# A fused attention and MLP kernel: sums and operands of the second batch's channel stage made during the first batch, and VectorE's order at the passage changed

**Profile.** How to read it: one execution, slowest core, us unless ns; L and a number is a source line. 1 busy time by engine, 2 the same in 40 slices (tenths; PEclk the granted TensorE clock), 3 DMA queues, 4 the chain that set the end, 5 groups by cost and what they waited for, 6 DMA issues and landing times.

```text
span 641.8 us, 11816 instructions
## 1 busy us (share of the span) xinstructions
PE 629.2 (98%) x3570; PEld 565.8 (88%) x3570; DVE 455.8 (71%) x858; ACT 326.1 (51%) x713; POOL 369.9 (58%) x342
## 2 busy tenths in 40 slices
PE   7999999999999999999999999999999899999998
PEld 3899999999999989998899988888888688888986
DVE  6899999999999728346464896755557987555535
ACT  4888888888889725113442356322234323332210
POOL 6676889999988327300010554865567757555630
DMA  6957668668654115200000110311111051211002
GB/s 187 309 167 215 184 171 225 186 183 199 161 157 120 44 43 185 96 0 1 2 0 1 66 66 2 132 66 65 65 66 66 17 213 66 68 65 65 1 1 98
DMA packets 29838, 64.59 MB, mean 101 GB/s; under 512 B 4520, under 2 KB 14504, under 8 KB 29800
## 3 DMA queue, kind: packets, MB, share of 16 engines
q1 hardware_dynamic: 28296, 58.62, 30.5%
q0 software_dynamic: 1344, 5.51, 3.0%
q10 hardware_dynamic: 160, 0.00, 0.0%
HBM read 48.62 MB, written 4.67 MB: 83 GB/s over the span
## 4 chain that ended last, share of the span: by engine, by line
PE 86%; DVE 7%; DMA 2%; issue 2%; POOL 1%; ACT 1%; SPq 1%; DVEq 0%; ACTq 0%; POOLq 0%
PE bank L737 19%; PE bank L738 18%; PE bank L739 18%; PE bank L788 10%; PE bank L802 5%; PE bank L804 5%; PE bank L756 5%; PE bank L757 5%; DVE BL L1466 2%; DMA qk_raw<-kkT 1%; PE bank L763 1%; DMA v_raw<-v 1%; DVE bn L1403 1%; DVE gate L1620 1%; PE bank L929 1%
## 5 line engine op out<-in xcount | busy, mean ns | idle before, releaser
L1365 DVE SCALAR_TENSOR_TENSOR PTl<-bank,PTh 128x384 fp32r<-128x384 f32 x192 | 97.9, 551 | 7.0 <-ACT PTh L1094 6.0
L1350 DVE TENSOR_SCALAR_CACHE_REDUCE negated<-bank 128x768 bf16<-128x768 f32 x96 | 91.9, 958 | 13.4 <-PE bank L757 10.2
L1094 ACT ACTIVATE PTh<-bank 128x384 fp32r<-128x384 f32 x192 | 84.1, 492 | 18.1 <-PE bank L788 17.1
L1099 ACT ACTIVATE Pe<-bank,neg_max 128x768 f32<-128x768 f32 x96 | 87.1, 907 | 5.1 <-DVE negated L1350 4.9
L788 PE MATMUL bank<-cst,Pe 128*128 128x128 f32 x576 | 81.0, 276 | 0.9 <-DVE PTl L1365 0.9
L737 PE MATMUL bank<-BH,W1H 128*128 128x384 f32 x224 | 76.2, 340 | 3.9 <-DVE C11s L1497 2.0
L788 PEld LDWEIGHTS bank<-cst,Pe 128*128 128x128 f32 x576 | 66.0, 140 | 12.1 <-DVE PTl L1365 3.4
L737 PE MATMUL bank<-W2H,Hh 128*128 128x512 f32 (+1 forms) x194 | 76.3, 393 | 0.4 <-DVE Hl L1503 0.4
L738 PE MATMUL bank<-W2L,Hh 128*128 128x512 f32 (+1 forms) x194 | 76.2, 393 | 0.0
L739 PE MATMUL bank<-W2H,Hl 128*128 128x512 f32 (+1 forms) x194 | 75.9, 391 | 0.0
L739 PE MATMUL bank<-BH,W1L 128*128 128x384 f32 x224 | 75.4, 337 | 0.0
(11 more groups left out here) (161 smaller groups left out, 1466.7 us busy)
## 6 DMA issues: line engine op xcount, KB each, us to landing
w_pair<-w_ch SPq DMA_DIRECT2D x16, 1024.0 KB, 5.0
q_raw<-qqT SPq DMA_DIRECT2D x16, 384.0 KB, 3.3
k_raw<-kkT SPq DMA_DIRECT2D x16, 384.0 KB, 3.9
v_raw<-v SPq DMA_DIRECT2D x16, 192.0 KB, 2.8
Xun<-OT SPq DMA_DIRECT2D x32, 96.0 KB, 2.8
Rden<-rden_rows SPq DMA_DIRECT2D x16, 192.0 KB, 3.8
qk_raw<-qqT SPq DMA_DIRECT2D x15, 192.0 KB, 3.2
qk_raw<-kkT SPq DMA_DIRECT2D x15, 192.0 KB, 3.5
```

Of the source, the lines that this page charges most:

```text
L1099: nc.scalar.activation(Pe[n % 2][:, :].rearrange("p (c n) -> p c n", c=2), bank[:, 2 * (n % 2):2 * (n % 2) + 2, 0:C], ACT.Exp, bias=neg_ma ...
L1350: nc.vector.tensor_scalar(halves(negated[:, :]), bank[:, 2 * (n % 2):2 * (n % 2) + 2, 0:C], -SCALE, NO_MATCH, ALU.mult, ALU.min, accum_out ...
L1365: nc.vector.scalar_tensor_tensor(out=PTl[m][part], in0=pt(n, j).rearrange("p (k q) -> p k q", k=HC), scalar=EVERY_KEY, in1=f32(PTh[m][part ...
```

**Starting point.**

| what | value |
| --- | --- |
| measured, median of 3 | 645.49 us (643.07 to 645.61) |
| the profiled execution | 643.63 us, span 641.8 us |
| TensorE busy, matmuls | 629.2 us, 98% of the span |
| VectorE, GpSimd, ScalarE busy | 71%, 58%, 51% |
| chain that ended last | TensorE 86%, VectorE 7% |
| one pair in the steady part, from the start of one copy of the first product (`P1s`) to the next | 15.67 us (438.87 to 454.54 us) |
| from the last such copy of pair 6 that waited for TensorE alone, to that of the second batch's third pair | 51.88 us for three pairs (485.90 to 537.78 us) |
| TensorE's granted clock | 1.00 in every stretch from 380 us on |

**Task.**

```python
attn_out = _attn_ref(q, k, v, proj)          # bucketed attention, 2 batches x 8 heads x 768 x 64
x = attn_out.transpose(0, 2, 1, 3).reshape(B, S, H * D)
x = _moe_ref(x, ...)                         # gated MLP with a spatial matmul
...
def _moe2_ref(x, g_ln, w_ch1, w_ch2):        # the stage that the change touches
    mu = np.mean(x, axis=-1, keepdims=True)
    var = np.mean((x - mu) ** 2, axis=-1, keepdims=True)
    xn = (x - mu) / np.sqrt(var + 1e-06) * g_ln          # 2 x 768 x 512
    ch = np.maximum(xn @ w_ch1, 0.0) @ w_ch2             # 512 -> 2048 -> 512
    return x + ch
```

**Patch.** The second batch gets two further sum buffers and high and low buffers of its own for operands 0 and 1. Its four sums are made by GpSimd in the first batch: one behind each of pairs 1, 2, 3 and 6. ScalarE makes the high parts of operands 0 and 1 behind pair 1, and GpSimd their low parts before pairs 2 and 3. VectorE's five other low parts are placed anew: 2 behind `U4s`, 3 behind `C22s` and its low part, 4 at the end of the last pair; 5 and 6 go into the first pair of the second batch, behind `C11s` and `U2s`, and the first final add goes behind `C11s` too.

```diff
+        Tlate = [put("Tlate0", [P, 2, C], F32)]
...
+        EARLY = 2
+        cursor[0] = base_late
+        BHlate, BLlate = ([put(f"{n}late{i}", [P, 2, C], F32R) for i in range(EARLY)] for n in ("BH", "BL"))
+        Tlate.append(put("Tlate1", [P, 2, C], F32))
...
+        def t_of(b, n):
+            return Tsum[n % 2] if b == 0 or n < 2 else Tlate[n - 2]
+        def operand_of(b, i):
+            return (BHlate[i], BLlate[i]) if b > 0 and i < EARLY else (BH[i], BL[i])
...
 # GpSimd
+            def early_low(i):
+                pool.wait_ge(b_hi, PRODUCTS + i + 1)
+                lo_of(BLlate[i][:, :, :], block_of(*T_BLOCK[i]), BHlate[i][:, :, :], b_lo)
...
             channel_pair(1, 1, 16)
+            t_sum_1(1)
+            early_low(0)
+            channel_pair(2, 0, 32)
+            t_sum_2(1)
+            early_low(1)
+            channel_pair(3, 1, 32)
+            t_sum_3(1)
...
                 channel_pair(g0 + NPR - 2, 0, 16 * (l0 + NPR // 2))
                 if b == 0:
-                    t_sums_12(1)
+                    t_sum_4(1)
                 channel_pair(g0 + NPR - 1, 1, 16 * (l0 + NPR // 2), more=b < B - 1)
-                if b == 0:
-                    t_sums_34(1)
...
 # ScalarE
                 channel_pair(b, g + 1, 1, 16 * (l + 2))
+                if b < B - 1:
+                    for i in range(EARLY):
+                        operand_hi(b + 1, i)
...
 # VectorE, channel_pair
                 if more:
                     w1_sum_1(g + 1, 1 - s, loads)
-                if adds:
-                    final_add(b - 1, 0)
...
                 add(C11s, s, 1, P1s)
+                if adds:
+                    operand_low(b, 5)
+                    final_add(b - 1, 0)
...
                 hidden_low(g, s, 0, 0, 0, C11s)
+                if adds:
+                    operand_low(b, 6)
...
                     w1_sum_4(g + 1, 1 - s)
-                if operands:
-                    for i in range(3):
-                        operand_low(b + 1, i)
                 if adds:
                     final_add(b - 1, 1)
                     final_add(b - 1, 2)
...
                 add(U4s, s, 3, U2s)
                 if operands:
-                    operand_low(b + 1, 3)
+                    for i in range(EARLY, 3):
+                        operand_low(b + 1, i)
...
                 hidden_low(g, s, 1, 1, 1, C22s)
+                if operands:
+                    for i in range(3, 4):
+                        operand_low(b + 1, i)
...
                 hidden_low(g, s, 3, 0, 1, C12s)
                 if operands:
-                    for i in range(4, PRODUCTS):
-                        operand_low(b + 1, i)
+                    operand_low(b + 1, 4)
```

More of the change, by code:

```diff
@@ L239, in bucket_attention_mlp_kernel @@
             "P1s", "U2s", "U3s", "U4s", "C11s", "C21s", "C22s", "C12s"))
+        Tlate = [put("Tlate0", [P, 2, C], F32)]
         assert cursor[0] <= end_a
+        EARLY = 2
+        cursor[0] = base_late
+        BHlate, BLlate = ([put(f"{n}late{i}", [P, 2, C], F32R) for i in range(EARLY)] for n in ("BH", "BL"))
+        Tlate.append(put("Tlate1", [P, 2, C], F32))
+        assert cursor[0] <= base_raw
         assert end_b <= nc.sbuf_usable_end, (end_b, nc.sbuf_usable_end)
@@ L634, in split_piece, with t_sum_1 @@
                     load_piece(n + 2)
-            def t_sums_12(b):
+            def t_sum_1(b):
                 pool.wait_ge(xn_copied, 2 * KD * (b + 1))
@@ L640, in t_sums_12, with t_sum_2, t_sum_3, t_sum_4 @@
                     pool.wait_ge(b_lo, PRODUCTS * b)
-                nc.gpsimd.tensor_tensor(Tsum[0][:, :, :], block_of(0, 1), block_of(0, 0), ALU.subtract).then_inc(t_sum, 1)
+                nc.gpsimd.tensor_tensor(t_of(b, 0)[:, :, :], block_of(0, 1), block_of(0, 0), ALU.subtract).then_inc(t_sum, 1)
+            def t_sum_2(b):
                 pool.wait_ge(t_sum, 4 * b + 1)
[L643 to L649, removed]
+                nc.gpsimd.tensor_tensor(t_of(b, 1)[:, :, :], block_of(1, 1), t_of(b, 0)[:, :, :], ALU.subtract).then_inc(t_sum, 1)
+            def t_sum_3(b):
+                if b == 0:
+                    pool.wait_ge(b_lo, 4)
+                nc.gpsimd.tensor_tensor(t_of(b, 2)[:, :, :], block_of(1, 1), block_of(0, 1), ALU.subtract).then_inc(t_sum, 1)
+            def t_sum_4(b):
+                pool.wait_ge(t_sum, 4 * b + 2)
+                nc.gpsimd.tensor_tensor(t_of(b, 3)[:, :, :], block_of(1, 0), t_of(b, 1)[:, :, :], ALU.subtract).then_inc(t_sum, 1)
+            def early_low(i):
+                pool.wait_ge(b_hi, PRODUCTS + i + 1)
+                lo_of(BLlate[i][:, :, :], block_of(*T_BLOCK[i]), BHlate[i][:, :, :], b_lo)
             def w2(g, s, loads):
@@ L712, in _ @@
                 split_piece(n)
-            t_sums_12(0)
-            t_sums_34(0)
+            t_sum_1(0)
+            t_sum_2(0)
+            t_sum_3(0)
+            t_sum_4(0)
             pool.wait_ge(s_mm, 2 * KU * B)
@@ L719, in _ @@
             channel_pair(1, 1, 16)
+            t_sum_1(1)
[5 more added lines that the diff above has]
+            t_sum_3(1)
             for b in range(B):
                 g0, l0 = NPR * b, NPR // 2 * b
-                with pool.Fori(1 - b, NPR // 2 - 1) as j:
+                with pool.Fori(2 * (1 - b), NPR // 2 - 1) as j:
                     for s in range(2):
@@ L931, in xn_transposes, with product @@
                 last.then_inc(xn_tr, 1)
-            def product(s, i, a):
+            def product(b, s, i, a):
+                high, low = operand_of(b, i)
                 for k in range(2):
@@ L937, in product @@
                     last = three(bank[:, H_BANK + (s + i) % 2, 0:C], W1H[s][:, cols], W1L[s][:, cols],
-                                 BH[i][:, k, :], BL[i][:, k, :], k == 0, k == 1)
+                                 high[:, k, :], low[:, k, :], k == 0, k == 1)
                 last.then_inc(p_mm, 1)
@@ L1013, in channel_pair @@
                     pe.wait_ge(b_lo, PRODUCTS * b + 1)
-                product(s, 0, 0)
+                product(b, s, 0, 0)
                 meanwhile(0)
@@ L1018, in channel_pair @@
                     pe.wait_ge(b_lo, PRODUCTS * b + 2)
-                product(s, 1, 1)
+                product(b, s, 1, 1)
                 meanwhile(1)
@@ L1024, in channel_pair @@
                     pe.wait_ge(b_lo, PRODUCTS * b + 3)
-                product(s, 2, 4)
+                product(b, s, 2, 4)
                 meanwhile(2)
@@ L1029, in channel_pair @@
                     pe.wait_ge(b_lo, PRODUCTS * b + 4)
-                product(s, 3, 3)
+                product(b, s, 3, 3)
                 meanwhile(3)
@@ L1035, in channel_pair @@
                     pe.wait_ge(b_lo, PRODUCTS * b + 5)
-                product(s, 4, 5)
+                product(b, s, 4, 5)
                 meanwhile(4)
@@ L1040, in channel_pair @@
                     pe.wait_ge(b_lo, PRODUCTS * b + 6)
-                product(s, 5, 2)
+                product(b, s, 5, 2)
                 meanwhile(5)
@@ L1045, in channel_pair @@
                     pe.wait_ge(b_lo, PRODUCTS * b + 7)
-                product(s, 6, 6)
+                product(b, s, 6, 6)
                 meanwhile(6)
@@ L1176, in operand_hi @@
             def operand_hi(b, i):
-                if b > 0:
+                if b > 0 and i >= EARLY:
                     act.wait_ge(p_mm, PRODUCTS * (NPR * b - 1) + i + 1)
@@ L1181, in operand_hi @@
                     act.wait_ge(t_sum, 4 * b + T_SUM[i] + 1)
-                    rounded(BH[i][:, :, :], Tsum[T_SUM[i] % 2][:, :, :], b_hi)
+                    rounded(operand_of(b, i)[0][:, :, :], t_of(b, T_SUM[i])[:, :, :], b_hi)
                 else:
-                    rounded(BH[i][:, :, :], block_of(*T_BLOCK[i]), b_hi)
+                    rounded(operand_of(b, i)[0][:, :, :], block_of(*T_BLOCK[i]), b_hi)
             def w1_high(g, s, i, loads):
@@ L1216, in channel_pair @@
                 prepare(0)
-                if operands:
-                    operand_hi(b + 1, 0)
                 act.wait_ge(added, START + 7 * g + 1)
@@ L1226, in channel_pair @@
                 if operands:
-                    operand_hi(b + 1, 1)
+                    operand_hi(b + 1, 2)
                 if not xns:
@@ L1231, in channel_pair @@
                 if operands:
-                    operand_hi(b + 1, 2)
                     operand_hi(b + 1, 3)
@@ L1461, in operand_low @@
                 dve.wait_ge(b_hi, PRODUCTS * b + i + 1)
+                high, low = operand_of(b, i)
                 if i in T_SUM:
-                    src = Tsum[T_SUM[i] % 2][:, :, :]
+                    src = t_of(b, T_SUM[i])[:, :, :]
                 else:
                     src = block_of(*T_BLOCK[i])
-                nc.vector.tensor_tensor(BL[i][:, :, :], src, f32(BH[i][:, :, :]), ALU.subtract).then_inc(b_lo, 1)
+                nc.vector.tensor_tensor(low[:, :, :], src, f32(high[:, :, :]), ALU.subtract).then_inc(b_lo, 1)
```

**After the run.** Faster: a run takes 0.58% less time than it did.

| | before | after |
| --- | --- | --- |
| median | 645.41 us (643.07 to 647.53) | 640.99 us (639.64 to 643.30) |
| ratio | 1 | 0.9942, 95% interval 0.9927 to 0.9956 |
| three pairs over the passage, from the `P1s` copy in the first batch's last pair | 51.88 us | 48.24 us |

By the ratio, the change made the kernel 0.58% faster, about 3.7 us; the two medians alone lie 4.4 us apart. The forecast gave a gain of over 0.5% a chance of 0.17; the interval reaches from 0.44% to 0.73%. The pairs are counted 0 to 15 from here on: 7 is the last of the first batch, 8 the first of the second. (Ahead of the prediction, the row of the table on three pairs begins with the copy in pair 7.)

What follows compares the result with a forecast made beforehand. The prediction took TensorE to bound the channel stage, with at most 4.9 us to win at the passage. Its sum was 645.49 - 1.5 = 644.0 us, range 641.8 to 645.9 us.

Steps and rivals of the forecast that it cites:

- The mark in the first batch's last pair: In the first batch's last pair, `C12s` should come about 1.5 us earlier, at a pair's 15.67 us behind the one before.
- The step that failed: From `C12s` of the last pair to `U4s` of the next, VectorE's work was to stay the same, 15.10 us.
- some tenths: At `U4s` of the next pair, gain of 1.5 us give or take some tenths, by VectorE's durations beside GpSimd.
- The loss that should stay: At the passage between the batches, about 3 us of loss were to stay, of at most 4.9 us to win.
- the three waits that the prediction named for TensorE: At the passage, for VectorE: 0.89 us for `U4s` in the last pair, 1.97 for `C11s`, 0.18 for `U4s` in the next.
- The first batch: GpSimd's four sums and two low parts fall into gaps of about 4.8 us a pair and should cost nothing.
- The wait for ScalarE's high part: Behind pair 1 GpSimd waits, weights come late, TensorE waits 2 to 3 us: 647 us; slower by over 0.5%: chance 0.05.

**Why the prediction was wrong.**

**The mark in the first batch's last pair: right.** The prediction said that taking two low parts off VectorE and putting the others behind `U4s` would bring `C12s` 1.5 us earlier. It came 1.49 us earlier: the stretch from `C12s` of the pair before to `C12s` of the last pair went from 17.19 to 15.70 us, a steady pair's time. With the two low parts put back on VectorE it was 16.35 us. Of the two reasons the first was enough: with the early sums, the early low parts and VectorE's old order it was 15.71 us, and with the early low parts taken away from that 16.92 us; with the new order alone it was 16.66 us.

**The step that failed: the time from `C12s` to `U4s` of the next pair.** The prediction counted VectorE's operations between these two marks, found the same ones before and after, and concluded that the stretch would stay at 15.10 us. It allowed "some tenths" for what GpSimd does beside them. It measured 12.84 us, 2.26 us less. The set of operations was indeed the same; their durations were not. The low parts of operands 4, 5 and 6 took 5.21 us from start to next start before and 3.53 us after, and `C12s` with two hidden low parts 2.54 and 1.98 us: 1.68 + 0.56 = 2.24 us of the 2.26. The trace before could have warned: there operand 6's low part alone took 2.04 us, and those of operands 0 and 1 took 1.81 us together.

**The main cause.** An operation of VectorE on two operands in SBUF lasts longer while GpSimd works, and the change lets VectorE meet less of GpSimd's work at the passage. A low part takes 0.94 to 0.95 us when GpSimd is idle and up to 2.05 us beside it; an add of this size that reads a bank takes 0.54 to 0.56 us either way. With GpSimd's work cut to 8 columns at the passage, and VectorE's work and order those of before, the stretch took 9.44 us (one execution, whose GpSimd leaves the other columns unmade). So 5.66 of the 15.10 us that the prediction took for VectorE's own work came from GpSimd working beside it, and the change won back 2.26 of them. Together with the 1.49 us of the last pair, and 0.11 us lost at the edges, this makes the 3.64 us by which the three pairs of the passage became shorter (51.88 to 48.24 us). Ahead of them in the first batch and behind them to the end the two traces differ by 0.01 and 0.08 us.

Where a hidden low part met one of GpSimd's sums, it ended just behind the sum: with the new order alone two sums ended at 502.99 and 505.12 us and two hidden low parts at 503.41 and 505.53 us, 0.42 and 0.41 us later; with the sums late it was 0.42 us (504.08 and 504.50 us). That looks like a wait for the end of GpSimd's operation, and not like a slower pace.

The Trainium skill, page "SBUF — State Buffer", section "Who interferes with whom", says that a VectorE instruction with two SBUF inputs contends with a GpSimd instruction that reads SBUF, that the lock on what they share is exclusive and issue order decides which of the two is blocked, and that a VectorE instruction with at most one SBUF input, outside the modes that use both ports, doesn't contend. The traces agree, in both directions: after the change a low part that started at 512.12 us together with GpSimd's took 0.95 us and GpSimd's took 2.11 us, against 1.27 to 1.29 us where it met no such operation of VectorE.

**No single part does it.** The change has three parts: GpSimd's four sums made early, two low parts made early on GpSimd, and VectorE's new order. The stretch from `C12s` to `U4s` took 15.10 us before and 12.84 us with all three. The early sums alone gave 14.55 us, the new order alone 15.39 us, these two without the early low parts 14.00 us, the sums and early low parts with the old order 14.41 us, and the new order and early low parts with late sums 14.50 us; the early low parts alone were not run. Sums made at the passage stretch the hidden low parts behind `C12s` (1.82 us in place of 0.56 us). With the old order the three low parts in a row take 5.09 us in place of 3.53, which is 1.56 of the 1.57 us that this order costs. That GpSimd gets its work done during the adds from the banks, when the low parts stand between these, is the likely reason, but no run shows it by itself. And if VectorE is late, GpSimd's weights begin closer behind `C12s` (0.13 us in place of 0.76 us). How much of the last point is chance of alignment was not tried.

**The loss that should stay.** The prediction left about 3 us at the passage. The three pairs took 48.24 us, 1.23 us above three steady pairs (47.01 us), and TensorE's one visible wait, for `U4s`, is 0.68 us. This is the same failed step: `U4s` came 2.26 us earlier than the count had it. Beside the three waits that the prediction named for TensorE, the trace before has a fourth, of 0.42 us for a hidden low part (at 503.25 us); after the change it is gone as well.

**The first batch: right.** GpSimd's added work was to fall into gaps and cost nothing. From the first pair's copy to the last pair's it took 105.58 us, against 105.57 us. The wait for ScalarE's high part, the way to a slower kernel, was there and took 0.67 us, off the path.

**What to carry to other kernels.**

A count of an engine's operations gives its time only if each keeps its duration. Before calling a stretch of VectorE fixed, compare the same operation's durations in the rows: where it takes 0.95 us in one place and 2.05 us in another, look at what GpSimd does in those places, and price the stretch at both. When VectorE bounds a passage, try moving GpSimd's work out of it and putting VectorE's two-operand work between adds that read the banks, and try them together; here the first alone won 0.80 us of the passage and the second alone 0.24 us, and both with two operations taken off VectorE 3.64 us.

**What the runs showed of the hardware that was not expected.**

With the sums late, TensorE waited 2.35 us for `U4s`, and its clock was then granted at 0.50, that is at 1.2 in place of 2.4 GHz, for about 3 us: product 5's matmuls came 0.32 us apart in place of 0.17 us. With the order alone it waited 2.46 us and the clock stayed at 1.00 in the profiled execution. The changed kernel's profiled execution has a wait of 2.43 us near its start (at 30.43 us, for a DMA), and there too the clock was granted at 0.50 behind it (32 to 35 us). So a wait's length alone didn't decide it.

The mean granted clock of a whole execution was 0.997 or lower in 15 of 31 executions of the kernel before (mean 646.1 us, against 644.8 us for the others) and in 5 of 13 of a second series. Beside the first series it was so in 7 of 10 with the sums late (longest wait of TensorE in the profiled channel stage 2.35 us), in 6 of 10 with the new order alone (2.46 us), in 5 of 10 with the old order in the changed kernel (1.80 us) and in none of 10 without early operands (1.34 us); beside the second, in 1 of 10 with the early sums alone (1.96 us). After the change it was so in 1 of 8, the one with the dip near the start. The gain doesn't rest on these dips: the 16 of the 31 executions before and the 7 of the 8 after that had a mean clock of 1.000 took 644.8 and 640.8 us in the mean, 4.0 us apart. Where in the kernel before the dips fell, no trace shows.
